# Strassen's scheme for the gate and value products of a fused attention and MLP kernel

**Trace summary.** The page is one execution under the profiler, slowest core; times in us unless marked ns, Lnnn a source line. Parts: engine busy times, 40 slices in busy tenths (PEclk is TensorE's granted clock), DMA queues, the critical chain, the costliest instruction groups (busy, mean ns, idle before and its releaser), DMA issues.

```text
span 1316.8 us, 21795 instructions
## 1 busy us (share of the span) xinstructions
PE 1310.1 (99%) x8618; PEld 1090.7 (83%) x8618; DVE 886.3 (67%) x1394; ACT 420.7 (32%) x808; POOL 121.0 (9%) x92
## 2 busy tenths in 40 slices
PE   9999999999999999999999999999999999999998
PEld 7778878888888888887888899888888888888887
DVE  5668667586575765756754668866766686677666
ACT  5344433444434344444332433311200120112000
POOL 0100101001000010010100531100100010020000
PEclk9999999999999999999999999999999999999999
DMA  9773435343534534333326486845354445545301
GB/s 356 242 271 125 158 123 164 121 167 99 184 94 157 170 119 162 125 121 105 115 76 234 144 312 264 309 141 180 127 176 161 128 119 193 181 146 188 101 0 64
DMA packets 117203, 211.41 MB, mean 161 GB/s; under 512 B 33904, under 2 KB 35952, under 8 KB 114032
## 3 DMA queue, kind: packets, MB, share of 16 engines
q1 hardware_dynamic: 90672, 203.21, 45.1%
q10 hardware_dynamic: 26432, 6.82, 2.3%
HBM read 168.04 MB, written 41.96 MB: 159 GB/s over the span
## 4 chain that ended last, share of the span: by engine, by line
PE 97%; DMA 1%; DVE 1%; issue 0%; ACT 0%; POOL 0%; POOLq 0%; ACTq 0%
PE psum L977 9%; PE psum L978 9%; PE psum L979 9%; PE psum L865 8%; PE psum L866 7%; PE psum L867 7%; PE psum L891 7%; PE psum L890 7%; PE psum L889 7%; PE psum L1020 4%; PE psum L1021 4%; PE psum L1022 4%; PE psum L810 3%; PE psum L831 1%; PE psum L836 1%; PE psum L841 1%
## 5 line engine op out<-in xcount | busy, mean ns | idle before, releaser
L865 PE MATMUL psum<-a_hi,m_hi 128*128 128x288 f32 x768 | 233.1, 303 | 0.9 <-DVE g_s L1612 0.7
L866 PE MATMUL psum<-a_lo,m_hi 128*128 128x288 f32 x768 | 226.4, 295 | 0.0
L867 PE MATMUL psum<-a_hi,m_lo 128*128 128x288 f32 x768 | 226.2, 295 | 0.0
L865 PEld LDWEIGHTS psum<-a_hi,m_hi 128*128 128x128 f32 x768 | 144.2, 188 | 46.6 <-issue 39.3
L1612 DVE SCALAR_TENSOR_TENSOR g_s<-g_s,psum 128x288 f32<-128x288 f32 x192 | 86.0, 448 | 114.0 <-ACT g_s L1286 113.8
L1296 ACT CAST g_hx<-g_h 128x288 fp32r<-128x288 f32 x192 | 83.2, 433 | 219.6 <-DVE g_h L1618 214.1
L891 PE MATMUL psum<-g_hx,wo_lo 128*128 128x512 f32 x384 | 152.0, 396 | 0.0
L890 PE MATMUL psum<-g_hx,wo_hi 128*128 128x512 f32 x384 | 151.4, 394 | 0.0
L889 PE MATMUL psum<-g_hx,wo_hi 128*128 128x512 f32 x384 | 150.6, 392 | 0.2 <-DVE g_hx L1633 0.2
L866 PEld LDWEIGHTS psum<-a_lo,m_hi 128*128 128x128 f32 x768 | 144.3, 188 | 4.2
L867 PEld LDWEIGHTS psum<-a_hi,m_lo 128*128 128x128 f32 x768 | 144.1, 188 | 0.0
(11 more groups left out here) (198 smaller groups left out, 2453.1 us busy)
## 6 DMA issues: line engine op xcount, KB each, us to landing
w_in<-in_w_gate SPq DMA_DIRECT2D x24, 1024.0 KB, 7.3
w_in<-in_w_val SPq DMA_DIRECT2D x24, 1024.0 KB, 5.2
wb_hi<-w_scratch SPq DMA_DIRECT2D x56, 256.0 KB, 2.8
wb_lo<-w_scratch SPq DMA_DIRECT2D x56, 256.0 KB, 3.1
w_hi<-w_scratch SPq DMA_DIRECT2D x49, 256.0 KB, 3.1
w_lo<-w_scratch SPq DMA_DIRECT2D x49, 256.0 KB, 4.2
kT<-in_kT SPq DMA_DIRECT2D x8, 1152.0 KB, 7.2
v_sb<-in_v SPq DMA_DIRECT2D x8, 1152.0 KB, 9.9
```

Of the source, the lines that this page charges most:

```text
L865: nc.tensor.matmul(in_ps[which], hi, a2_hi[:, t, par, :], start=par == 0, stop=False)
L866: nc.tensor.matmul(in_ps[which], hi, a2_lo[:, t, par, :], start=False, stop=False)
L867: last = nc.tensor.matmul(in_ps[which], lo, a2_hi[:, t, par, :], start=False, stop=par == 1)
```

**Timings so far.**

| | before |
|---|---|
| time | 1319.18 us |
| profiled execution, span | 1316.8 us |
| PE (TensorE) busy | 1310.1 us, 99% |
| DVE (VectorE) busy | 886.3 us, 67% |
| ACT (ScalarE) busy | 420.7 us, 32% |
| POOL (GpSimd) busy | 121.0 us, 9% |
| 322 to 566 us: PE, DVE, ACT, POOL busy | 243.9, 160.3, 103.8, 15.9 us |
| granted TensorE clock, all 40 slices | 9 (90% or more of full speed) |

**Reference program.**

```
p_packed = softmax(p k^T / 8) v          # per batch (8) and head (8); 576 tokens, 32 packed rows, head_dim 64
x  = softmax(q p_packed^T / 8) p_packed  # -> 4608 x 512
xn = x / sqrt(mean(x*x, -1) + 1e-6) * rms_g
g  = xn @ w_gate;  val = xn @ w_val      # 512 x 1536
y  = (g * sigmoid(g) * val) @ w_out      # 1536 x 512
out = (((y @ w1) * (y @ w2)) @ w3) @ w_out2   # 512 x 1024, 1024 x 1024, 1024 x 512
```

**Modification.** A feature pair (chunks 2j and 2j+1), the two row halves of M (the parities) and the two token halves make a 2x2x2 block product. `step` computes it with seven products in the order P1, P6, P7, P4, P2, P5, P3, for gate and for value, each product three matmuls of 288 columns. The first four stay in one PSUM bank as a running sum (start only at P1), and so do P5 and P3; ScalarE copies the sum out after each of the first three, VectorE adds after the last three. The `outof` matmuls of the pair before become `fill`, placed after each product by the table FILL. The M items now produce, for one feature pair, four quarters; ScalarE copies them out, GpSimd forms three more (four operations) and the lo parts, ScalarE the hi parts. The token side is combined likewise (`combine`, `hi_x`, `lo_x`). The product with the gram matrix (Z), for the mean square, is one fp32 matmul per parity in every batch, where three fp32r ones were used from the second batch on. The stores of `rest` move from ScalarE's queue to SyncE's, and kT and qT share two buffers.

```diff
-            def into(b, t, f, n):
-                if f == 0:
-                    pe.wait_ge(a2lo_ready, 2 * b + t + 1)
-                if t == 0 and f % 4 == 0:
-                    freed(pe, "M", b, f // 4 * 2 + 1)
-                for which in range(2):
...
-                    for par in range(2):
-                        hi, lo = m_hi[f // 4][:, which, par, cols], m_lo[f // 4][:, which, par, cols]
-                        nc.tensor.matmul(in_ps[which], hi, a2_hi[:, t, par, :], start=par == 0, stop=False)
-                        nc.tensor.matmul(in_ps[which], hi, a2_lo[:, t, par, :], start=False, stop=False)
-                        last = nc.tensor.matmul(in_ps[which], lo, a2_hi[:, t, par, :], start=False, stop=par == 1)
+STEPS = (P1, P6, P7, P4, P2, P5, P3)
+FILL = ((2, 2), (2, 2), (2, 2), (1, 1), (2, 2), (2, 1), (1, 2))
+            def step(q, n, which):
...
+                if i == P1 and q:
+                    pe.wait_ge((gsum_ready, vsum_ready)[which], 3 * q)
+                if i in (P6, P7, P4):
+                    pe.wait_ge((g_copied, v_copied)[which], 3 * q + n)
+                if i == P2:
+                    pe.wait_ge((u_ready, h_ready)[which], 4 * q + 1)
+                if i in (P5, P3):
+                    pe.wait_ge((gsum_ready, vsum_ready)[which], 3 * q + n - 4)
+                hi, lo = m_hi[q % M_SETS][:, M_AT[i], which, :], m_lo[q % M_SETS][:, M_AT[i], which, :]
+                nc.tensor.matmul(in_ps[which], hi, x_hi[i][:], start=i in (P1, P2, P5), stop=False, skip_group_check=True)
+                nc.tensor.matmul(in_ps[which], hi, x_lo[i][:], start=False, stop=False, skip_group_check=True)
+                nc.tensor.matmul(in_ps[which], lo, x_hi[i][:], start=False, stop=True, skip_group_check=True).then_inc((gp_done, vp_done)[which], 1)
...
+            for q in range(SUPER):
+                filled = 0
+                for n in range(Q):
+                    for which in range(2):
+                        step(q, n, which)
+                        for _ in range(FILL[n][which]):
+                            if q:
+                                fill(q - 1, filled)
+                            filled += 1
+                    for spot in SPOTS:
+                        if SPOT_STEP[spot] == n and spot_item(q, spot):
+                            item(*spot_item(q, spot))
```

VectorE's order within a pair, after the items of the attention, and the sums on GpSimd:

```diff
+                gated(q, 0)
+                hidden(q, 0)
+                whole(q, 1, 0)
+                whole(q, 1, 1)
+                remainder(q, 0)
+                gated(q, 1)
+                whole(q, 2, 0)
+                hidden(q, 1)
+                whole(q, 2, 1)
...
+                remainder(q, 1)
+                gated(q, 2)
+                whole(q, 3, 0)
+                hidden(q, 2)
+                whole(q, 3, 1)
...
+                gated(q, 3)
+                remainder(q, 2)
+                hidden(q, 3)
...
+            def sum_m(n):
...
+                nc.gpsimd.tensor_tensor(part(P7), part(P3), part(P5), ALU.subtract).then_inc(m_sum_ready, 1)
+                nc.gpsimd.tensor_tensor(part(P5), part(P5), part(P1), ALU.subtract).then_inc(m_sum_ready, 1)
...
+                nc.gpsimd.tensor_tensor(part(P6), part(P7), part(P1), ALU.add).then_inc(m_sum_ready, 1)
...
+                nc.gpsimd.tensor_tensor(part(P4), part(P2), part(P6), ALU.subtract).then_inc(m_sum_ready, 1)
+            def lo_m(n):
+                s = n % M_SETS
+                pool.wait_ge(m_hi_ready, 2 * n + 2)
+                nc.gpsimd.tensor_tensor(m_lo[s][:], m_raw[s][:], m_hi[s][:].bitcast(F32), ALU.subtract).then_inc(m_lo_ready, 1)
```

More of the change, by code:

```diff
@@ L83, with spot_item @@
 W_BUFS = 2
[L86 to L98, removed]
+def spot_item(q, spot):
+    b, j = divmod(q, JS)
+    if (j, spot) not in ITEMS:
+        return None
+    kind, ahead, part = ITEMS[j, spot]
+    return (kind, b + ahead, part) if b + ahead < B else None
 def item_numbers():
@@ L105, in item_numbers @@
         number[item] = len(number)
-    for n in range(LAST):
-        for item in slot_items(n):
-            number[item] = len(number)
+    for q in range(SUPER):
+        for spot in SPOTS:
+            if spot_item(q, spot):
+                number[spot_item(q, spot)] = len(number)
     return number
@@ L178, in build @@
             gc, gram = at("gc", [P, 2, NP]), at("gram", [P, 2, P])
-            a2 = at("a2", [P, 2, HALF])
+            a2 = [at(f"a2_{i}", [P, 2, HALF]) for i in range(2)]
             wz = at("wz", [P, 2, HALF])
@@ L183, in build @@
             a2T = at("a2T", [P, 2, 2, HALF])
-            g_s, g_h = at("g_s", [P, HALF]), at("g_h", [P, HALF])
-            gram_hi, gram_lo = at("gram_hi", [P, 2, P], F32R), at("gram_lo", [P, 2, P], F32R)
-            z_hi, z_lo = at("z_hi", [P, 2, HALF], F32R), at("z_lo", [P, 2, HALF], F32R)
+            xt = at("xt", [P, HALF])
+            ident, mask = at("ident", [P, P]), at("mask", [P, P])
+        with ExitStack() as st:
+            at = alloc(st)
+            at("attention", [P, 17408])
+            g_s = [at(f"g_s{i}", [P, HALF]) for i in range(2)]
+            g_h = at("g_h", [P, HALF])
+            acc = [at(f"acc{i}", [P, 2, HALF]) for i in range(3)]
+            for i in (P1, P6, P7, P4, P2):
+                x_hi[i] = at(f"xh_{i}", [P, HALF], F32R)
         w_raw, w_lo, w_hi = [None] * PAIRS, [None] * PAIRS, [None] * PAIRS
[L190 to L194, removed]
         with ExitStack() as st:
@@ L236, in build, with folded @@
             wo_lo = at("wo_lo", [P, FC, DM], F32R)
[L237 to L240, removed]
+            m_hi, m_raw, m_lo = [None] * M_SETS, [None] * M_SETS, [None] * M_SETS
+            def folded(s):
+                m_raw[s], m_lo[s] = raw_and_lo(st, f"m{s}", [P, Q, 2, P])
+                m_hi[s] = at(f"m_hi{s}", [P, Q, 2, P], F32R)
+            folded(2)
+            x_hi[P3] = at(f"xh_{P3}", [P, HALF], F32R)
+            at("m_gap", [P, BANK - HALF])
+            folded(0)
+            folded(1)
+            x_lo[P1] = at(f"xl_{P1}", [P, HALF], F32R)
+            for i in (P6, P7):
+                x_sum[i], x_lo[i] = raw_and_lo(st, f"x{i}", [P, HALF])
         with ExitStack() as st:
@@ L287, in build @@
             g_res = at("g_res", [P, 4, TILE2])
-            g_hx = [at(f"g_hx{i}", [P, 2, S], F32R) for i in range(2)]
+            g_h1 = [at(f"g_h1{i}", [P, 2, S], F32R) for i in range(2)]
         with ExitStack() as st:
@@ L505, in _ @@
                 load_fuse(0, c)
-            load_kp(0)
+            load_p(0)
+            for t in range(2):
+                load_k(0, t)
             for c in range(3, 5):
@@ L517, in _ @@
                 load_fuse(1, c)
-            for part in range(2):
-                load_w_in(0, part)
-            load_kp(1)
+            for n in range(2):
+                load_w_in(n)
+            load_p(1)
+            for t in range(2):
+                load_k(1, t)
             load_v(1)
@@ L555, in _ @@
[L555 to L567, removed]
+            for t in range(2):
+                load_q(1, t)
@@ new lines, in _ @@
+            for q in range(SUPER):
+                b, j = divmod(q, JS)
+                if q:
+                    for fh in range(2):
+                        store_rest(q - 1, fh)
+                if j == 0:
+                    load_p(b + 2)
+                    load_v(b + 2)
+                if j == 1:
+                    if b:
+                        store_y(b - 1)
+                    load_k(b + 2, 0)
+                if j == 2:
+                    load_k(b + 2, 1)
+                load_w_in(q + 4)
+                if j in (2, 3):
+                    load_q(b + 2, j - 2)
+                if j == 4 and b + 1 < B:
+                    spread_r(b + 1)
+                if q == SUPER - 2:
+                    sp.wait_ge(xl_ready, Q * B)
+                    load_w12(0)
+                    for (k, h), i in (((0, 0), P1), ((0, 1), P7), ((1, 0), P2), ((1, 1), P3)):
+                        sp.dma_start(xo_raw[:, i, :, :], x_parts[0, k, h]).then_inc(x_loaded, 16)
+                    load_w12(1)
+                    sp.wait_ge(vp_done, Q * (SUPER - 2))
+                    for c in range(3):
+                        load_rest(c)
+                if q == SUPER - 1:
+                    sp.wait_ge(vp_done, Q * (SUPER - 1))
+                    for c in range(3, 7):
+                        load_rest(c)
@@ L568, in _ @@
+            sp.wait_ge(vp_done, Q * SUPER)
+            load_rest(7)
+            load_rest(8)
+            load_rest(9)
+            for fh in range(2):
+                store_rest(SUPER - 1, fh)
+            load_rest(10)
+            load_rest(11)
             store_y(B - 1)
@@ L712, in sum_x @@
                 nc.gpsimd.tensor_tensor(t1, b22, t2_, ALU.subtract).then_inc(x_sum_ready, 1)
[L714 to L720, removed]
+            gain(0)
+            for t in range(2):
+                add_parities(0, t)
+            inverse_rms(0)
+            sum_m(0)
```

(205 more changed lines are left out.)

443 lines of the change are left out of this document (176 added, 267 removed), and 5 rows, old and new, of the table ITEMS.

**Estimate beforehand.** TensorE was taken as the limit: 38 us saved, about 3 and 4 us given back, made 1288 us; waits of 14 to 29 us led to 1304 us predicted, range 1284 to 1328.

**After the run.** Slower: a run takes 13.2% more time than it did.

The changed kernel takes 1492.72 us (median; 1491.58 to 1495.14), the kernel before 1318.93 us in the same job: 1.132 times as long, interval 1.1307 to 1.1337. It is 174 us slower, and far outside the range that was given.

A forecast was written before the change was run, and what follows sets the result against it.

The forecast's parts named there:

- TensorE bounds this stage: Gate and value stage: TensorE sets the time, busy 243.9 of 244 us; no other engine is above two thirds.
- the rates: Gate and value stage: 288-column matmuls follow each other every 0.13 us; GpSimd takes 2.6 ns per element.
- the fewer matmuls give 38 us: Gate and value stage: 42 matmuls per feature pair in place of 48 save 0.79 us per pair, 38 us in all.
- no engine is full: Per pair of some 13.7 us, VectorE about 10.5, ScalarE 10, GpSimd 9; in-order work costs waits of 0.3 to 0.6.
- The shares: Gate and value stage, per pair of some 13.7 us: VectorE about 10.5 us, over three quarters; GpSimd about 9 us.
- the chain of the second half of a pair: Copy after the M item through last gating: about 5.6 us against TensorE's 4.7; TensorE waits 14 to 29 us in all.
- its slow case: VectorE comes late in softmax pairs too; waits reach 1.1 us per pair, kernel 1328 us; slower overall had chance 0.25.
- 1288: Whole kernel: time in us with TensorE still the limit, before the waits within pairs.
- 5 to 20: Whole kernel: gain in us expected to remain after waits of 14 to 29 us.
- The gram product in fp32: Gram product in fp32, not fp32r: costs about 3 us back, a guess.
- The 4 us for the first pair: First pair of the gate and value stage: no output matmuls to fill its waits, about 4 us more.

**Why the prediction was wrong.**

**The main cause.** The change gives GpSimd some 7.2 us of SBUF-reading arithmetic for each of the 48 feature pairs (one subtraction of 4.06 us and four sums of about 0.8 us). While it reads SBUF, VectorE's instructions with two SBUF inputs do not proceed: a softmax subtraction that takes 0.76 us took 4.51 us beside it, and TensorE, which the change makes wait for VectorE within every pair, stood for 3.2 us behind it. Of TensorE's 128 us of idle time in the stage 99 lie before the fifth product of a pair. The longest of these waits, 5.1 us in the last pair of each batch, stood there for a token sum that GpSimd formed behind its long subtraction; with that sum moved ahead of it the subtraction's reading held VectorE for 4.14 us instead, and the kernel took 1497.6 us, no less than the 1492.7 us of the changed kernel. With GpSimd's subtraction and sums both left out, 144 of the 174 us were gone (1349.0 us). With the subtraction alone turned into memsets, which hold GpSimd slightly longer (4.8 us) but read nothing, and with a token sum moved ahead of it, the time was 1410.6 us, against 1497.6 us for that move with the reads: 87 us for the reading of the long subtraction alone.

**That TensorE bounds this stage and the rates.** Right: 0.13 us between 288-column matmuls before and after, and GpSimd's 2.6 ns per element gave 4.6 us for what measured 4.06 us.

**That the fewer matmuls give 38 us.** Too large for what was left of it. With GpSimd's weight work left out the 288-column matmuls took 286.5 us from start to start (idle times not counted), 313.5 us before, so 27 us: there are more waits and items between them, and after one the second matmul starts 0.24 us behind the first at full clock too, where 0.13 us is usual. In the changed kernel itself they took 311.0 us, nearly all of the gain lost to half clock and restarts, and the unchanged output matmuls took 33 us more than before.

**That no engine is full, so only order costs, 0.3 to 0.6 us per pair.** This is the step that failed: the wait was added up from instruction lengths of the kernel before, with no term for what GpSimd's reading does to VectorE, and TensorE's idle time came to 2.7 us per pair. VectorE's busy time per pair measured 12.3 us and not 10.5; ScalarE's 9.5 and GpSimd's 8.4 us were below the 10 and 9 that were forecast. The shares (VectorE over three quarters, GpSimd two thirds) were added up from lengths in a kernel whose GpSimd was busy for 9% of the time. There such an instruction rarely met another, and its row says nothing of what it takes beside a busy GpSimd. The lengths were not independent: the small operation on 96 x 6 elements went from 0.17 to 1.69 us. The Trainium skill, "SBUF — State Buffer", section "Who interferes with whom", has the rule that was needed, two SBUF inputs against a GpSimd read; the trace agrees, with the additions from PSUM at 449 ns throughout.

**That the chain of the second half of a pair costs 14 to 29 us.** The chain is real and its size was about right where it stands alone. In four pairs of the last batch, without attention and at full clock, the kernel without GpSimd's weight work took 50.9 us and, with VectorE's additions left out as well, 48.6 us: 0.6 us per pair for the additions, against 0.3 to 0.6. That the two agree is partly luck: the chain was summed to 5.6 us, where its 1.0 and 0.43 us and eight steps of 0.41 to 0.47 us make 4.7 to 5.2, against 4.7 us of TensorE's work, which leaves a wait of 0 to 0.5 us. For the whole kernel its place was wrong. The larger waits are before the fifth product, in the pairs with the softmax, the mean square or the token side (5.1 us in the last pair of a batch, 3.2, 2.3 and 1.7 us in three others). The prediction named the softmax pairs only for its slow case, at 1.1 us per pair and 1328 us; 48 times 1.1 us on top of 1288 make 1341 us, and the measured idle time alone was 2.7 us per pair. By its own terms, too, 14 to 29 us of wait leave 2 to 17 us of gain, not 5 to 20.

**What was left out: the clock.** Waits were counted at their length. The waits for the gating, like that at 334 to 337 us, were followed by matmuls 0.24 us apart; 113 us of the stage ran at 1.2 in place of 2.4 GHz, worth up to 56 us of work. Idle time grew by 126 us and the stage by 167 us, though it has 38 us of matmuls fewer, and most of the difference is this. With GpSimd's subtraction and sums left out, 3 us ran at half clock.

**The small terms.** The gram product in fp32 cost nothing: 10.6 us for seven batches, where the fp32r form took 11.0 us, against a guess of 3 us. The 4 us for the first pair were not separated; the stage began 6.8 us later than before.

**What stays open.** With GpSimd's weight work left out the kernel is still 32 us slower than before. 36 us of idle time are in that stage, mostly before the fifth product of the last pairs of a batch and before the seventh and the first. With VectorE's additions left out as well the kernel took 1344.3 us, only 5 us less, but with 27 us at half clock in place of 3, in the last pair of each batch above all, so that run does not say what the additions cost over the whole kernel. Why the idle time of those last pairs brought half clock in that run and none in the other is open, and ScalarE's copies and the token side were not taken apart.

**What to carry to other kernels.**

Before work that reads SBUF goes to an idle GpSimd, look at what VectorE runs beside it: here its instructions with two SBUF inputs waited for GpSimd's whole instruction (4.51 us for one of 0.76 us), and those with a PSUM operand did not (additions at 449 ns). Lengths read in a kernel where the two seldom meet don't hold in one where they do, so price the overlap, not the sum of busy times. And when a wait has two causes in parallel, undoing one shows nothing: here moving a token sum ahead of GpSimd's long subtraction was worth nothing alone and 30 to 45 us once that subtraction was in seven pieces or read nothing. A total can hide two effects as well: look at single pairs, at the same clock, before a part is cleared of cost.

**What the runs showed of the hardware.**

- Seven GpSimd instructions of 256 elements (about 0.77 us each) in place of one of 1792 (4.06 us) take 1.3 us more of GpSimd and made the kernel 29 us faster: the mean softmax subtraction beside them fell from 2.63 to 0.985 us.
- A GpSimd memset (1.6 us for 1792 elements) leaves a VectorE subtraction of two SBUF inputs at 758 ns, but holds a VectorE scalar operation on 96 x 6 elements for up to 1.6 us, 0.17 us otherwise. "SBUF — State Buffer" of the Trainium skill lists such scalar operations among those that may take the shared pair in a two-port mode; the 1.6 us agree.
- The granted clock fell to 0.50 again and again in a kernel whose TensorE was busy for 84% of the time between 330 and 570 us; what it had done before was to stand idle, 3.2 us in the stretch shown. In the run with seven pieces and the token sum first the stretches at half clock sum to 21 us, where they sum to 113 us in the changed kernel.
